# Row maxima of a clustered attention: halves of the rows, two tiles to a unit, constants from GpSimd

### What does this kernel compute?

```python
# q, k, v: (2, 8, 768, 64); centroids: (8, 16, 64); 16 heads in all
q_n, k_n, c_n = q / |q|, k / |k|, centroids / |centroids|
q_assign = argmax_c(q_n @ c_n.T)          # nearest of 16 clusters
k_assign = argmax_c(k_n @ c_n.T)
scores = where(q_assign == k_assign, q @ k.T / 8, -1e9)
scores = scores - max(scores, axis=-1)
attn = exp(scores); attn = attn / (sum(attn) + 1e-9)
x = attn @ v                              # then x -> rational FFN -> soft MoE
```

### Which lines change?

The 24 maximum tiles of a pair are put in order by halves of the queries, 12 and 12, and each half has its own transposed row (`m_item`), its own DMA (`send_m`) and its own semaphore. From step 0 on, two tiles run in each unit: those of the next pair from unit 3 on, and its last six in units 0 to 2 of its own step; its second row is transposed in unit 3 and sent by SyncE between the K and the Q operands of pair s+2. In step -1 only the first half of pair 0 is done; its second half follows in units 0 to 3 of step 0, three to a unit. The row goes to the spare columns of a maximum bank in place of `misc`. Constant rows of `ops`, before this copied by 8 DMAs from a tile that VectorE filled, are written by 30 memsets on GpSimd. ScalarE issues the loads of the centroids and of q for pairs 0 and 1; SyncE issues k for both at the start. `hi` has two buffers. In step -2 and -1 more banks are used for the preparation. The weight splits stand in later units, and evacuations stand ahead of the exponentials of their unit.

```diff
-    W_HI = (4, 6, 8, 9)
-    W_LO = (5, 7, 9, 10)
+    W_HI = (6, 7, 8, 10)
+    W_LO = (7, 8, 10, 11)
+    W_FIRST = (8, 9, 10, 11)
-        hi = sb("hi", [P, 2, S], F32R, att)
+        hi = sb("hi", [P, 2, 2, S], F32R, att)
+        mxrow = mbank[1][0:T, HALF:HALF + P]
+        OFF = 3
+        def max_tiles(s, u):
+            if s == -1:
+                return [(0, 3 * (u - 4) + j) for j in range(3)] if 4 <= u < 8 else []
+            if s == 0 and u < 4:
+                return [(0, NHM + 3 * u + j) for j in range(3)]
+            if s == 0 and u < 6:
+                return [(1, 3 * (u - 4) + j) for j in range(3)]
+            if 0 <= s < NP - 1 and u >= OFF:
+                return [(s + 1, 2 * (u - OFF) + j) for j in range(2)]
+            if s >= 1 and u < OFF:
+                return [(s, NMAX - 2 * (OFF - u) + j) for j in range(2)]
+            return []
+        def max_row(s, u):
+            if s == -1 and u == 8:
+                return 0, 0
+            if s == 0 and u == 4:
+                return 0, 1
+            if 0 <= s < NP - 1 and u == 9:
+                return s + 1, 0
+            if s >= 1 and u == OFF:
+                return s, 1
+            return None
+        def send_m(eng, m, half):
+            eng.wait_ge(mT_taken, 2 * m + half + 1)
+            for head, row in ((0, 96), (1, 32)):
+                eng.dma_start(ops[row:row + 1, m % OPR, head, Q2, half * HALF:(half + 1) * HALF].bitcast(F32),
+                              mrow[head * TH:(head + 1) * TH, half, :].bitcast(F32)).then_inc(dist_m[m % OPR][half], 16)
             # SyncE
-                sp.wait_ge(fill_set, 1)
-                fill_rows((Q1, K1))
-                load_kq(1)
+                load_x(sp, 1, 0)
...
+                    if s >= 1 and r is None:
+                        send_m(sp, s, 1)
                     if r is not None:
                         for x_, t1, t2 in ((0, K1, K2), (1, Q1, Q2)):
+                            if s >= 1 and x_ == 1:
+                                send_m(sp, s, 1)
                             sp.wait_ge(hi_ready, 4 * r + 2 * x_ + 2)
...
-                        if r + 2 < NP:
-                            sp.wait_ge(raw_ready, 4 * (r + 1))
-                            load_kq(r + 2)
-                    if m is not None:
-                        sp.wait_ge(mT_taken, m + 1)
-                        for head, row in ((0, 96), (1, 32)):
-                            sp.dma_start(ops[row:row + 1, m % OPR, head, Q2, :].bitcast(F32),
-                                         mrow[head * T:(head + 1) * T, :].bitcast(F32)).then_inc(dist_m[m % OPR], 16)
+                    if s == -1:
+                        load_kq(2)
+                    if s >= 0 and m is not None:
+                        send_m(sp, m, 0)
                     if r is not None:
...
+                        if r >= 1 and r + 2 < NP:
+                            sp.wait_ge(raw_ready, 4 * (r + 1))
+                            load_kq(r + 2)
             # GpSimd
+                for slot in range(OPR):
+                    areas = [(r0, 32, head, t, 0.0) for t in (Q1, K1) for head, r0 in ((0, 64), (1, 0))]
+                    areas += [(r0, 32, head, t, 0.0) for t in (Q2, K2) for head, r0 in ((0, 96), (1, 32))]
+                    areas += [(r0, 1, head, K2, 1.0) for head, r0 in ((0, 96), (1, 32))]
+                    for i_, (r0, rows, head, t, value) in enumerate(areas):
+                        pool.memset(ops[r0:r0 + rows, slot, head, t, :].bitcast(F32), value).then_inc(filled, 1)
...
             # TensorE, scores
-                    if u == 0 and head == 0:
-                        pe.wait_ge(dist_m[i % OPR], 32 * (i // OPR + 1))
+                    if kt == 0 and head == 0:
+                        pe.wait_ge(dist_m[i % OPR][h], 32 * (i // OPR + 1))
             # ScalarE
+                act.dma_start(cent[:, 0, :], centroids.rearrange("h c d -> (h c) d")).then_inc(cent_in, 16)
+                load_x(act, 0, 1)
+                load_x(act, 1, 1)
...
-                        if 0 <= s + 1 < NHALF // WS and u in W_HI:
+                        if s == -1 and u == 9:
+                            act.wait_ge(filled, NFILL)
+                            send_m(act, 0, 0)
+                        if s == 0 and u == 5:
+                            send_m(act, 0, 1)
+                        if 0 <= s + 1 < NHALF // WS and u in (W_HI if s >= 0 else W_FIRST):
```

More of the change, by code:

```diff
@@ L59, in clustered_attention_rational_ffn_soft_moe @@
     NMAX = 2 * T * 2
+    NHM = NMAX // 2
+    NFILL = 10
     SR = 3
@@ L113, in clustered_attention_rational_ffn_soft_moe @@
         ohT = sb("ohT", [64, S], F32R, att)
-        fill = sb("fill", [32, 2, S], F32R, att)
         wsplit = sb("wsplit", [P, WS, 2, 512], F32R, att)
@@ L125, in clustered_attention_rational_ffn_soft_moe @@
         ohs = sb("ohs", [64, 2], F32, att)
-        pmax = sb("pmax", [P, 2 * T, 2], F32, att)
-        negm = sb("negm", [P, 2 * T], F32, att)
-        mrow = sb("mrow", [2 * T, P], F32R, att)
+        pmax = sb("pmax", [P, 2, T, 2], F32, att)
+        negm = sb("negm", [P, 2, T], F32, att)
+        mrow = sb("mrow", [T, 2, P], F32R, att)
         cent = sb("cent", [P, 2, D], F32, att)
@@ L195, in rawbank, with clbank, ohbank, z_off @@
         def rawbank(r, n):
-            return sbank[n] if r == 0 and n < 3 else misc
+            return sbank[n] if r <= 1 and n < 3 else misc
+        def clbank(r, h):
+            return zbank if r == 0 and h == 1 else misc
+        def ohbank(r, h):
+            return obank if r == 0 and h == 1 else misc
+        mxrow = mbank[1][0:T, HALF:HALF + P]
[22 more added lines that the diff above has]
+            return None
+        def z_off(g):
+            return 3 if T * g + T + 3 >= UN * (NP - 1) else 5
         cent_in, coef_in, cent_dup_in = sem("cent_in"), sem("coef_in"), sem("cent_dup_in")
-        kq_in = [sem(f"kq_in{i}") for i in range(2)]
+        kq_in = [[sem(f"{x_}_in{i}") for x_ in "kq"] for i in range(2)]
         v_in = [sem(f"v_in{i}") for i in range(3)]
@@ L204, in clustered_attention_rational_ffn_soft_moe @@
         dist_oh = [sem(f"dist_oh{i}") for i in range(OPR)]
-        dist_m = [sem(f"dist_m{i}") for i in range(OPR)]
-        fill_set, filled = sem("fill_set"), sem("filled")
+        dist_m = [[sem(f"dist_m{i}_{h}") for h in range(2)] for i in range(OPR)]
+        filled = sem("filled")
         ident_set, const_set, dve_const, pool_self = sem("ident_set"), sem("const_set"), sem("dve_const"), sem("pool_self")
@@ L293, in clustered_attention_rational_ffn_soft_moe, with load_x @@
         Q1, Q2, K1, K2 = range(4)
+        def load_x(eng, p, x_):
+            for head in range(2):
+                eng.dma_start(kqn[:, p % 2, x_, :, head, :],
+                              (k_v, q_v)[x_][2 * p + head].rearrange("p (t d) -> p t d", d=D)).then_inc(kq_in[p % 2][x_], 16)
         def steps():
@@ L724, in load_kq @@
                 def load_kq(p):
[L725 to L728, removed]
+                    load_x(sp, p, 0)
+                    load_x(sp, p, 1)
                 def load_v(p):
@@ L732, in load_v @@
                                  v_v[2 * p:2 * p + 2].rearrange("h p n -> p h n")).then_inc(v_in[p % 3], 16)
[L734 to L746, removed]
+                load_x(sp, 0, 0)
                 def spread(t, r0, r1, src, p, head, signal):
                     sp.dma_start(ops[r0:r1, p % OPR, head, t, :].bitcast(F32), src.bitcast(F32)).then_inc(signal, 16)
-                sp.wait_ge(fill_set, 1)
-                fill_rows((Q1, K1))
-                load_kq(1)
+                load_x(sp, 1, 0)
                 for s, i, m, r in steps():
@@ L773, in _ @@
                         for x_, t1, t2 in ((0, K1, K2), (1, Q1, Q2)):
+                            if s >= 1 and x_ == 1:
+                                send_m(sp, s, 1)
                             sp.wait_ge(hi_ready, 4 * r + 2 * x_ + 2)
-                            h_src = hi[:, x_, :]
+                            h_src = hi[:, r % 2, x_, :]
                             l_src = lo[:, x_, :]
@@ L795, in _ @@
                                 spread(Q2, 0, 32, l_src[64:96], r, 1, sig)
-                        if r + 2 < NP:
-                            sp.wait_ge(raw_ready, 4 * (r + 1))
-                            load_kq(r + 2)
-                    if m is not None:
-                        if m == 0:
-                            sp.wait_ge(filled, 128)
-                        sp.wait_ge(mT_taken, m + 1)
-                        for head, row in ((0, 96), (1, 32)):
-                            sp.dma_start(ops[row:row + 1, m % OPR, head, Q2, :].bitcast(F32),
-                                         mrow[head * T:(head + 1) * T, :].bitcast(F32)).then_inc(dist_m[m % OPR], 16)
+                    if s == -1:
+                        load_kq(2)
+                    if s >= 0 and m is not None:
+                        send_m(sp, m, 0)
```

(168 more changed lines are left out.)

### What does the profiler show before the change?

The page is one execution under the profiler, slowest core; times in us unless marked ns, Lnnn a source line. Parts: engine busy times, 40 slices in busy tenths (PEclk is TensorE's granted clock), DMA queues, the critical chain, the costliest instruction groups (busy, mean ns, idle before and its releaser), DMA issues.

```text
span 673.4 us, 8382 instructions
## 1 busy us (share of the span) xinstructions
PE 592.6 (88%) x2885; PEld 389.1 (58%) x2885; DVE 462.8 (69%) x778; ACT 353.2 (52%) x644; POOL 160.8 (24%) x106
## 2 busy tenths in 40 slices
PE   2395999999999998889899999899999999978954
PEld 1143545455555554544688888788888888753311
DVE  4374657575756566646799999999999999852103
ACT  4031565656565565446666666666666666531002
POOL 0020685857575767620000000000000000000000
PEclk9999999999999999989999999999999999999988
DMA  8996949595949292436077777765556755564984
GB/s 183 213 257 164 298 114 281 126 276 131 287 121 281 79 285 70 144 122 253 1 281 281 284 286 291 263 256 189 202 200 230 293 192 188 211 226 169 389 317 187
DMA packets 75882, 145.15 MB, mean 216 GB/s; under 512 B 31968, under 2 KB 42304, under 8 KB 69696
## 3 DMA queue, kind: packets, MB, share of 16 engines
q1 hardware_dynamic: 75840, 144.62, 66.8%
HBM read 101.81 MB, written 19.92 MB: 181 GB/s over the span
## 4 chain that ended last, share of the span: by engine, by line
PE 63%; DVE 19%; ACT 6%; SPq 4%; DMA 4%; issue 3%; DVEq 0%; ACTq 0%
PE bank L693 12%; PE bank L706 12%; PE bank L987 10%; PE bank L973 9%; PE bank L950 7%; DVE pmax L1215 2%; PE bank L398 2%; DVE hd L649 2%; DVE hd L652 2%; DVE gh L646 2%; DVE gl L655 2%; PE bank L906 2%; DVE hw L629 2%; SPq L750 2%; DMA wec<-in_moe_w_dram 2%
## 5 line engine op out<-in xcount | busy, mean ns | idle before, releaser
L1215 DVE TENSOR_REDUCE pmax<-bank 128x1 f32<-128x384 f32 x192 | 102.9, 553 | 76.7 <-PE bank L950 76.0
L1067 ACT ACTIVATE pr<-bank 128x384 f32<-128x384 f32 x192 | 89.9, 489 | 111.1 <-PE bank L973 106.9
L693 PE MATMUL bank<-xhl,wr 128*128 128x512 f32 x576 | 138.3, 389 | 0.1
L693 PEld LDWEIGHTS bank<-xhl,wr 128*128 128x128 f32 x576 | 108.0, 188 | 23.4 <-issue 0.6
L706 PE MATMUL bank<-wr,gh 128*128 128x512 f32 x384 | 118.3, 389 | 0.0
L858 POOL TENSOR_TENSOR psm<-pr,psm 128x768 f32<-128x768 f32 x52 | 94.8, 1824 | 45.9 <-ACT pr L1067 45.9
L973 PE MATMUL bank<-ops 128*128 128x384 f32 x384 | 98.4, 355 | 0.2 <-DMA ops<-mrow 0.2
L950 PE MATMUL bank<-ops 128*128 128x384 f32 x192 | 79.7, 423 | 16.6 <-DVE pmax L1215 6.3
L987 PE MATMUL bank<-pr,vn 128*64 128x384 f32 x384 | 83.5, 513 | 10.2 <-ACT ou L1073 10.2
L706 PEld LDWEIGHTS bank<-wr,gh 128*128 128x128 f32 x384 | 72.1, 188 | 14.9
L973 PEld LDWEIGHTS bank<-ops 128*128 128x128 f32 x384 | 68.3, 192 | 21.0 <-issue 12.6
(11 more groups left out here) (155 smaller groups left out, 653.7 us busy)
## 6 DMA issues: line engine op xcount, KB each, us to landing
wr<-w_kept_dram SPq DMA_DIRECT2D x48, 1024.0 KB, 4.8
w_kept_dram<-wsplit SPq DMA_DIRECT2D x32, 512.0 KB, 4.4
wea<-in_moe_w_dram SPq DMA_DIRECT2D x32, 512.0 KB, 5.8
wec<-in_moe_w_dram SPq DMA_DIRECT2D x24, 512.0 KB, 9.0
ops<-hi SPq DMA_DIRECT2D x48, 192.0 KB, 5.2
wraw<-in_moe_w_in_dram SPq DMA_DIRECT2D x16, 256.0 KB, 5.3
wraw<-in_moe_w_out_dram SPq DMA_DIRECT2D x16, 256.0 KB, 5.5
web<-in_moe_w_dram SPq DMA_DIRECT2D x8, 512.0 KB, 7.4
```

Of the source, the lines that this page charges most:

```text
L693: last = pe.matmul(hbank[n % HB][:, :], wr[:, n % WR, 0, w_, kd * P:(kd + 1) * P], xhl[:, c, x_, kd, :], start=(i_ == 0), stop=(i_ == len( ...
L1067: act.activation(pr[:, n % PR, head, :], sbank[e % SR][:, 0:HALF], ACT.Exp, scale=SCALE).then_inc(exp_done, 1)
L1215: dve.tensor_reduce(pmax[:, idx // 2, idx % 2:idx % 2 + 1], mbank[n % 2][:, 0:HALF], AX.X, ALU.max).then_inc(mx_taken, 1)
```

### What were the times without the change?

| | before |
|---|---|
| median of 3 runs | 671.97 us (670.9 to 672.71) |
| the profiled execution's own time | 675.22 us |
| its span | 673.4 us |
| TensorE busy (share of the span) | 592.6 us (88%) |
| VectorE / ScalarE / GpSimd busy | 462.8 / 353.2 / 160.8 us |
| maximum tiles on VectorE (L1215), 192 | 102.9 us, 553 ns each |
| sums on GpSimd (L858), 52 | 94.8 us, 1824 ns each |
| weight splits on GpSimd (L877), 32 | 41.1 us, 1286 ns each |
| `ops<-hi` DMAs, median from issue to landing | 5.2 us |
| first product of scores (L973) starts at | 57.77 us |

### What was predicted before the run?

The prediction took the head's chain of loads and DMA issues, and nearly always busy TensorE meeting a new wait mid-step, to decide: 672 - 17 (head) + 13 (steps) = 668 us, range 648 to 686.

### Did it help?

The edit cost 2.3% of the run time.

The changed kernel takes 688.96 us (median of 4 runs, 684.8 to 691.72) against 672.34 us: a ratio of 1.0228 with a 95% interval of 1.0192 to 1.0265. It is slower, by 17 us (2.3%), and the interval lies above 1. The profiled execution has a span of 689.9 us (673.4 before).

What follows compares the result with a forecast made beforehand.

Steps and rivals of the forecast that it cites:

- 17 gained at the head: Attention's head: first scores near 40 us, not 57.8; the 3.8 us wait goes, step 0 takes about 4 more; net 17 earlier.
- 13 lost in the steps: Later attention steps: +2.5 us in each of five steps, 12 together, and 1 in the last two.
- Unit 6 waits for the second row: Middle of each later step: the row, behind the K issues, lands at about 20 to 22 us; TensorE arrives near 16.5.
- TensorE stands still some 4 us: Wait at unit 6: 1.5 to 2 us made up through fewer waits on reductions and evacuations; +2.5 in each of five steps.
- TensorE also loses clock in that stall: Strongest way to the other side, in the steps: lost clock and a later row, 5 us a step, ending at 680; slower 0.36.
- The one-hot rows and the twelve tiles: Head: one-hot rows land near 25 us, not 31.2; twelve maximum tiles take some 11 us in place of 22.
- And 1 in the last two steps: Last two attention steps: 1 us lost, beside 12 in the five steps before.

### Why was the prediction wrong?

The kernel became slower because the second maximum row of a pair, which the change sends in the middle of the step that needs it, was issued behind the eight DMAs of the next K operands. TensorE stood still for maximum rows 38.2 us in all, and ran at 1.2 GHz in place of 2.4 for 3 to 9 us after each of the six long waits, in steps 0 to 5 (worked out from the granted clock of the stretches behind them). With the two issues of the second row moved ahead of the eight, and nothing else, the kernel takes 648.4 us in place of 689.0, and is 3.4% faster than before the change (ratio 0.9656, interval 0.9604 to 0.9709). That part of the loss is shown, not argued.

The prediction was 668 us: 17 gained at the head (the attention up to the first scores, and step 0), 13 lost in the steps. The wait was in it, and so was the sign of each part; both sizes were off, and in the same direction. By the spans of the two profiled executions the head gained 9.8, the steps lost 24.3, and the FFN and the experts took 2.0 more.

- *Unit 6 waits for the second row, and the row lands 20 to 22 us into the step, while TensorE gets there near 16.5.* Right, at the upper edge: TensorE got there at 16.35 us in each of steps 1 to 5, and went on at 21.6 to 22.7 us in steps 1 to 4 and at 24.4 in step 5. The rows of before gave what was needed for this, the start of unit 6 and the 13 us that the block of issues took.
- *TensorE stands still some 4 us, and makes up 1.5 to 2 through fewer waits: +2.5 in each of five steps.* This is the step that failed. What is made up was nearly right: with the row early, a step takes 31.8 us against 33.9 before. The late row cost 4.6 us a step beside that (the waits themselves were 5.3 to 6.3 us in steps 1 to 4 and 8.1 in step 5). The term that the sum put at nothing is the clock: at 1.2 GHz behind the waits, a step lost 2.3 us more. Together a step cost 4.9 us more than before, not 2.5. For the whole kernel: with the row just as late but TensorE kept busy over the waits, the ratio to before is 1.0040 and not 1.0228; that difference, 0.0188 of 672 us, is 12.6 us for the clock (9 to 16 by the intervals). From 1.0040 to the 0.9656 of the early row are 25.8 us more, for the lateness itself.
- *TensorE also loses clock in that stall and the row lands later, 5 us a step, which ends at 680.* The loss of clock in this strongest way to the other side is what happened, and its 5 us a step met the 4.9; as the row landed little later than the forecast's 20 to 22 us, that the two met so closely is in part luck. It was priced too low in total, because it kept the 17 us of the head.
- *The head: 17 us earlier, with the first scores near 40.* Mis-sized: step 1 starts 9.8 us earlier. The first scores start at 44.5 us. The one-hot rows and the twelve tiles went nearly as forecast (the rows landed at 26.4, the last tile was reduced at 38.3), but from there it took 6.2 us to the first scores, where before it took 3.8. Two things ended at about the same time there: the landing of the first row, which ScalarE had issued from 39.31 to 41.35, and the one-hot transposes of pair 1, which TensorE's order puts in front and which waited 3.2 us for VectorE; no run parts the two. And step 0 has the same disease: TensorE waited 4.65 us there for the row that ScalarE sends.
- *And 1 in the last two steps.* From step 5 to the FFN the loss was 4.7 us, where the forecast had 2.5 for step 5 and 1 for the rest; step 5 has the longest wait of all, 8.1 us. The 2 us in the FFN and the experts came on top and were not foreseen; their cause is open.

Beside the clock: the Trainium skill, "TensorE: Matmul & The Clock Gate", section "HAM oscillation — how this bites in real kernels", describes a kernel whose clock falls anew at every wait for a DMA, and prices that at half of the time spent at half clock. The trace agrees on the mechanism: in step 3 the granted clock went from 1.00 to 0.50 over a wait of 5.3 us, and stayed at 1.00 when TensorE was kept busy over it. By that price the 8.6 us of step 3 would cost 4.3 us, an estimate; the runs show 2.9 us in that step, so here that price is too high. In the traces the two units behind the wait took 8.2 us at 1.2 GHz and 4.6 at 2.4, and 0.5 us of that was made up in the units behind them.

### What carries over to other kernels?

When a transfer is moved from "one step ahead" to "in the step that needs it", count its place in the queue of the engine that issues it: all that stands before it is part of its latency, and a 3 KB row can be worth more than the megabyte ahead of it. Put what is waited for soonest first; here the order of two issues was worth some 38 us (ratios of 1.0228 and 0.9656 to before). And where TensorE stands still for several microseconds once per step, price the wait with the time at half clock behind it: here about half as much again as the wait.

### What did the runs show of the hardware?

A queue of its own did not make a small DMA quick here while the DMA engines were full. In step 0 of the changed kernel ScalarE sends the row from its own queue; the second issue ended at 61.53 us and the scores could start at 66.84, 5.3 us later, while the stretch from 55 to 68 us has the DMA engines at 94% or more throughout. In the kernel before, with the DMA engines at 2%, the first scores started 1.1 us after the end of the row's second issue (56.68 and 57.77). That the load makes the difference is argued from such pairs; no run changed the load alone. The Trainium skill, "DMA: Bandwidth & Descriptors", section "Queues, rings and completion order", says that the queues of SyncE and ScalarE are rings on the same 16 DMA engines; the 5.3 us fit that, and do not show it by themselves.

The chain of waits also has a false lead. It names GpSimd's constant rows for the time from 2.1 to 22.6 us (memsets of 32x768, 0.74 us each). But SyncE's one-hot issues for pair 0 wait for ten of the memsets only, done near 10 us, and they start at 22.39, right behind VectorE's second `ohT` copy, which ended at 22.30. Why the later memsets stand in the chain is not shown; a likely reason is that they count up the same semaphore at about that time (one ended at 21.78).
